# Three interleaved streams of an attention shifted by a step against each other, and an expert stage with its balancing spread out

## What was changed

In attention, all three engines now weave the tail first and the preparation second. TensorE takes the preparation one level step later than ScalarE and VectorE do; VectorE takes the tail one level step later than TensorE and ScalarE do. The tail goes by one step per level step, and an output part is one step on all engines where it was several. In the experts, the largest logit is turned, reduced and spread by TensorE and VectorE where GpSimd did it; the exponential stands behind the second up group; balancing rounds follow every second group from the fifth on. The first expert (half-experts 0 and 1) is summed without weights, and its sum is weighted in half-expert 2; half-expert 0 has three down banks, and the cleared sums fall away. In `scalar_attention` (not shown but for its weave) the yields are changed as in `tensor_attention`.

```diff
--- before.py
+++ after.py
@@ -52,7 +52,8 @@
 RQ = NF1 // N_PIECE
 RING = 4
 WEAVE_NATURAL = (1, 1, 2, 2, 2, 3, 3, 3, 3, 3, 3, 3, 1)
-WEAVE_TAIL = (2, 2, 1, 1, 1, 1, 1, 1, 1, 1, 1)
+WEAVE_TAIL = (1,)
+LATER = (0,)
 
 
 def shape_constants():
...
@@ -84,13 +85,13 @@
         return self.table.get(name, self.step) if self.table else self.step
 
 
-def woven(main, natural, tail):
+def woven(main, *others):
 
     for k, _ in enumerate(main):
-        for steps, other in ((WEAVE_NATURAL, natural), (WEAVE_TAIL, tail)):
+        for other, steps in others:
             for _ in range(steps[min(k, len(steps) - 1)]):
                 next(other, None)
-    for other in (natural, tail):
+    for other, _ in others:
         for _ in other:
             pass
 
...
                     ins.then_inc(T.sem, T.tick("chunk_state", u, c))
-                    if c % 2:
+                    if c % 2 or c == NCH - 2:
                         yield
                 pe.wait_ge(A.sem, A.at("diagonal_copied", u))
                 for g, c0, n_c, i in Y_PARTS:
...
@@ -407,16 +408,13 @@
                             if c:
                                 ins = pe.matmul(out, states[:, c, h, :], qt[:, hc * CH:(hc + 1) * CH], start=False, stop=True,
                                                 tile_position=(0, r * 64))
-                        if c % 2:
-                            if c == c0 + n_c - 1:
-                                ins.then_inc(T.sem, T.tick("y", u, i))
-                            yield
+                    ins.then_inc(T.sem, T.tick("y", u, i))
                     yield
 
             for _ in natural(0):
                 pass
             for u in range(NU):
-                woven(unit(u), natural(u + 1) if u + 1 < NU else iter(()), tail(u - 1) if u else iter(()))
+                woven(unit(u), (tail(u - 1) if u else iter(()), WEAVE_TAIL), (natural(u + 1) if u + 1 < NU else iter(()), LATER + WEAVE_NATURAL))
             for _ in tail(NU - 1):
                 pass
 
...
@@ -581,11 +579,9 @@
                         ve.wait_ge(T.sem, T.at("chunk_state", u, c))
                         tt(nxt, nxt, ds, ALU.add, "state", u, c)
                     settle()
-                    if c % 2:
+                    if c % 2 or c == NCH - 2:
                         yield
                 for g, c0, n_c, i in Y_PARTS:
-                    for _ in range(n_c // 2):
-                        yield
                     rows, cols, n = slice(0, 64 + HD), slice(c0 * CH, (c0 + n_c) * CH), n_c * CH
                     ve.wait_ge(A.sem, A.at("y_high", u, i))
                     tt(yl[rows, g, cols], sum_bank("y_low", u, i)[rows, 0:n], yh[rows, g, cols].bitcast(F32), ALU.subtract, "y_low", u, i)
...
@@ -604,7 +600,7 @@
                 pass
             totals(0)
             for u in range(NU):
-                woven(unit(u), natural(u + 1) if u + 1 < NU else iter(()), tail(u - 1) if u else iter(()))
+                woven(unit(u), (tail(u - 1) if u else iter(()), LATER + WEAVE_TAIL), (natural(u + 1) if u + 1 < NU else iter(()), WEAVE_NATURAL))
             for _ in tail(NU - 1):
                 pass
 
...
@@ -703,7 +697,7 @@
             for _ in natural(0):
                 pass
             for u in range(NU):
-                woven(unit(u), natural(u + 1) if u + 1 < NU else iter(()), tail(u - 1) if u else iter(()))
+                woven(unit(u), (tail(u - 1) if u else iter(()), WEAVE_TAIL), (natural(u + 1) if u + 1 < NU else iter(()), WEAVE_NATURAL))
             for _ in tail(NU - 1):
                 pass
 
...
@@ -984,6 +978,17 @@
         def tile_of(u, n):
             return u * NTT + n
 
+        def down_bank(u, n, t):
+
+            return bank[4 + ((n * PT + t) % 3 if u == 0 else t)]
+
+        FIRST_SUM, EVERY = 4, 2
+
+        def sum_after(g):
+
+            step, off = divmod(g - FIRST_SUM, EVERY)
+            return step if off == 0 and 0 <= step < SINKHORN else None
+
         def tensor_experts():
             for n in range(NTT):
                 for k in range(KD):
...
                                 is_transpose=True, start=True, stop=True)
             ins.then_inc(T.sem, T.tick("logits_turned"))
-            balanced = 0
+            def between(g):
+                if g == 0:
+                    pe.wait_ge(V.sem, V.at("row_max"))
+                    pe.matmul(bank[6][0:1, 0:P], small[:, 7:8], ident[:, :], is_transpose=True, start=True, stop=True).then_inc(
+                        T.sem, T.tick("max_turned"))
+                if g == 1:
+                    pe.wait_ge(V.sem, V.at("max"))
+                    pe.matmul(bank[6][:, P:P + 1], ones[0:1, :], small[0:1, 8:9], start=True, stop=True).then_inc(T.sem, T.tick("max_spread"))
+                if sum_after(g) is not None:
+                    pe.wait_ge(V.sem, V.at("column_sums", sum_after(g)))
+                    pe.matmul(bank[7][:, 256:256 + E], ones[:, :], colv[:, :], start=True, stop=True).then_inc(
+                        T.sem, T.tick("column_sums", sum_after(g)))
+
+            group = 0
             for u in range(HALVES):
                 i = u % 2
                 pe.wait_ge(A.sem, A.at("expert_split", u))
...
@@ -1012,23 +1030,30 @@
                                 ins = three(bank[f][:, :], W1h[i][:, k, f * P:(f + 1) * P], W1l[i][:, k, f * P:(f + 1) * P],
                                             x_tile(n)[:, 0, k, :], x_tile(n)[:, 1, k, :], k == 0, k == KD - 1)
                             ins.then_inc(T.sem, T.tick("up", u, n, f))
-                            if balanced < SINKHORN:
-                                pe.wait_ge(V.sem, V.at("column_sums", balanced))
-                                pe.matmul(bank[7][:, 256:256 + E], ones[:, :], colv[:, :], start=True, stop=True).then_inc(
-                                    T.sem, T.tick("column_sums", balanced))
-                                balanced += 1
+                            between(group)
+                            group += 1
                     else:
                         pe.wait_ge(V.sem, V.at("hidden_low", u, n, NFH - 1))
                         for t in range(PT):
                             ts = slice(t * P, (t + 1) * P)
-                            if u or n:
+                            if u == 0:
+                                if n * PT + t >= 3:
+                                    pe.wait_ge(V.sem, V.at("added", 0, *divmod(n * PT + t - 3, PT)))
+                                elif t == 2:
+                                    pe.wait_ge(A.sem, A.at("exponential"))
+                            elif u == 1 and n == 0:
+                                if t < 3:
+                                    pe.wait_ge(V.sem, V.at("added", 0, NTT - 1, t + 1))
+                                else:
+                                    pe.wait_ge(V.sem, V.at("balanced"))
+                            else:
                                 pe.wait_ge(V.sem, V.at("added", *divmod(tile_of(u, n) - 1, NTT), t))
-                            elif t == 3:
-                                pe.wait_ge(V.sem, V.at("balanced"))
                             for f in range(NFH):
-                                ins = three(bank[4 + t][:, 0:D], Hh[hb][:, f, ts], Hl[hb][:, f, ts], W2h[i][:, f, :], W2l[i][:, f, :],
+                                ins = three(down_bank(u, n, t)[:, 0:D], Hh[hb][:, f, ts], Hl[hb][:, f, ts], W2h[i][:, f, :], W2l[i][:, f, :],
                                             f == 0, f == NFH - 1)
                             ins.then_inc(T.sem, T.tick("down", u, n, t))
+                            between(group)
+                            group += 1
 
         def vector_experts():
             def settled(ins, *name):
...
@@ -1046,8 +1071,11 @@
                 lg = bank[7][:, 0:NT * E]
                 ve.wait_ge(T.sem, T.at("logits_turned"))
                 ve.reduce_max(small[:, 7:8], lg, AX_X).then_inc(V.sem, V.tick("row_max"))
+                yield
+                ve.wait_ge(T.sem, T.at("max_turned"))
+                ve.reduce_max(small[0:1, 8:9], bank[6][0:1, 0:P], AX_X).then_inc(V.sem, V.tick("max"))
+                yield
                 ve.wait_ge(A.sem, A.at("exponential"))
-                ve.wait_ge(G.sem, G.at("acc_cleared"))
                 for step in range(SINKHORN):
                     settled(ve.reduce_sum(rowv[:, :], Pw[:, :, :], AX_X))
                     settled(ve.tensor_scalar(rowv[:, :], rowv[:, :], EPS_SUM, None, ALU.add))
...
@@ -1065,22 +1093,39 @@
             split(0)
             balancing = balance()
             next(balancing)
+            group = 0
+
+            def between(g):
+                if g == 0 or g == FIRST_SUM - 2 or sum_after(g) is not None:
+                    next(balancing, None)
+
             for u in range(HALVES):
                 e = u // 2
                 for what, n in up_tiles():
                     hb = n % 2
                     if what == "up":
                         for f in range(NFH):
```

(39 more changed lines are left out.)

## The computation

```python
def _attn_ref(q, k, v, a_re, a_im):            # (4, 8, 768, 48) each
    ...
    mag = np.sqrt(a_re * a_re + a_im * a_im)
    scale = np.minimum(mag, 0.999) / (mag + 1e-06)
    a_re_n, a_im_n = (a_re * scale, a_im * scale)
    ...
    for t in range(S):
        ar, ai = (a_re_n[:, :, t, :, None], a_im_n[:, :, t, :, None])
        new_re = ar * S_re - ai * S_im
        new_im = ar * S_im + ai * S_re
        kv = np.einsum('bhd,bhe->bhde', k[:, :, t], v[:, :, t])
        S_re, S_im = (new_re + kv, new_im)
        y[:, :, t] = np.einsum('bhd,bhde->bhe', q[:, :, t], S_re)
    ...

def _moe2_ref(x, w_gate, w1, w2):              # (3072, 384), E = 8 experts, F = 1024
    logits = x @ w_gate
    logits = logits - logits.max()
    P = np.exp(logits)
    for _ in range(8):
        P /= P.sum(1, keepdims=True) + 1e-09
        P /= P.sum(0, keepdims=True) + 1e-09
        P *= N / E
    out = np.zeros((N, D), dtype=np.float32)
    for e in range(E):
        h = np.maximum(x @ w1[e], 0.0)
        ye = h @ w2[e]
        out += P[:, e:e + 1] * ye
    ...
```

## Baseline

| what | value |
|---|---|
| median of 3 runs | 2941.44 us (2940.82 to 2942.5) |
| the profiled execution's own time | 2940.09 us |
| its span in the trace | 2938.8 us |
| TensorE busy | 2448.5 us (83%) |
| VectorE busy | 1618.7 us (55%) |
| ScalarE busy | 900.9 us (31%) |
| GpSimd busy | 258.0 us (9%) |

### Profiler output for the unedited kernel

One profiled execution on the slowest core, in us unless ns is written; L12 is line 12 of the kernel. 1 busy time (PEld: TensorE's weight loads), 2 busy tenths in 40 slices (PEclk: granted clock), 3 DMA queues, 4 the chain that ended last, 5 costly groups with the idle time before them and its releaser, 6 DMA issues.

```text
span 2938.8 us, 49949 instructions
## 1 busy us (share of the span) xinstructions
PE 2448.5 (83%) x22046; PEld 2160.4 (74%) x22046; DVE 1618.7 (55%) x2473; ACT 900.9 (31%) x1421; POOL 258.0 (9%) x199
## 2 busy tenths in 40 slices
PE   1365355455477999998999999999999999999999
PEld 1254344344375888866998999899999999999998
DVE  7877877878757988865333333333333333333333
ACT  3143133224227988871112111211111111111111
POOL 0000000000004666550000000000000000000000
PEclk8566666666668999999999999999999999999999
DMA  2001101201115000001000000000000000000001
GB/s 73 4 34 58 44 16 58 79 2 58 37 51 174 1 1 1 1 22 43 1 22 22 2 21 22 22 1 22 22 22 1 22 22 22 1 22 22 1 11 54
DMA packets 62279, 82.02 MB, mean 28 GB/s; under 512 B 27504, under 2 KB 44144, under 8 KB 62064
## 3 DMA queue, kind: packets, MB, share of 16 engines
q1 hardware_dynamic: 62064, 78.83, 8.3%
HBM read 64.67 MB, written 14.16 MB: 27 GB/s over the span
## 4 chain that ended last, share of the span: by engine, by line
PE 68%; DVE 2%; ACT 1%; issue 1%; DMA 1%; POOL 0%; SPq 0%; ACTq 0%; DVEq 0%; POOLq 0%
PE bank L801 22%; PE bank L803 22%; PE bank L802 22%; PE bank L355 1%; DVE KQ L425 0%; PE bank L391 0%; PE bank L368 0%; PE bank L406 0%; DMA Wg<-in_moe_w_gate 0%; POOL gl L937 0%; DVE W L425 0%; ACT AT L616 0%; PE bank L307 0%; PE bank L408 0%; DMA entry<-in_moe_w_out 0%
## 5 line engine op out<-in xcount | busy, mean ns | idle before, releaser
L1114 ACT ACTIVATE Hh<-bank 128x512 fp32r<-128x512 f32 x384 | 229.7, 598 | 1314.9 <-PE bank L803 1314.9
L1076 DVE SCALAR_TENSOR_TENSOR Hl<-bank,Hh 128x512 fp32r<-128x512 f32 x384 | 265.6, 692 | 520.5 <-ACT Hh L1114 520.2
L1082 DVE SCALAR_TENSOR_TENSOR acc<-bank,Pw,acc 128x384 f32<-128x384 f32 x384 | 237.2, 618 | 506.6 <-PE bank L803 506.6
L803 PE MATMUL bank<-W2h,Hl 128*128 128x384 f32 x1536 | 514.1, 335 | 0.0
L801 PE MATMUL bank<-W2h,Hh 128*128 128x384 f32 x1536 | 514.0, 335 | 0.0
L802 PE MATMUL bank<-W2l,Hh 128*128 128x384 f32 x1536 | 513.6, 334 | 0.0
L803 PE MATMUL bank<-x_rest,W1l 128*128 128x512 f32 x960 | 374.8, 390 | 0.0
L802 PE MATMUL bank<-x_rest,W1h 128*128 128x512 f32 x960 | 374.6, 390 | 0.0
L801 PE MATMUL bank<-x_rest,W1h 128*128 128x512 f32 x960 | 373.9, 389 | 0.0
L801 PEld LDWEIGHTS bank<-W2h,Hh 128*128 128x128 f32 x1536 | 288.3, 188 | 3.1
L802 PEld LDWEIGHTS bank<-W2l,Hh 128*128 128x128 f32 x1536 | 288.3, 188 | 3.1
(11 more groups left out here) (160 smaller groups left out, 3610.1 us busy)
## 6 DMA issues: line engine op xcount, KB each, us to landing
entry<-in_moe_w SPq DMA_DIRECT2D x32, 768.0 KB, 5.5
x_rest<-x_store SPq DMA_DIRECT2D x10, 768.0 KB, 8.0
entry<-in_a_re SPq DMA_DIRECT2D x8, 576.0 KB, 3.9
entry<-in_a_im SPq DMA_DIRECT2D x8, 576.0 KB, 5.0
entry<-in_q SPq DMA_DIRECT2D x8, 576.0 KB, 6.6
K<-in_k SPq DMA_DIRECT2D x8, 576.0 KB, 7.7
Vs<-in_v SPq DMA_DIRECT2D x8, 576.0 KB, 6.2
x_store<-yh SPq DMA_DIRECT2D x16, 288.0 KB, 3.4
```

The costliest lines, as they stand in the source:

```text
L803: return pe.matmul(out, al, bh, start=False, stop=last)
L1076: ve.scalar_tensor_tensor(out=Hl[hb][:, f, :], in0=bank[f][:, :], scalar=0.0, in1=Hh[hb][:, f, :].bitcast(F32), op0=ALU.max, op1=ALU.subtr ...
L1082: ve.scalar_tensor_tensor(out=row, in0=bank[4 + t][:, 0:D], scalar=Pw[:, n * PT + t, e:e + 1], in1=row, op0=ALU.mult, op1=ALU.add).then_in ...
L1114: ac.activation(Hh[hb][:, f, :], bank[f][:, :], ACT.Relu).then_inc(A.sem, A.tick("hidden_high", u, n, f))
```

## Measured

The edit saved 2.5% of the run time.

The changed kernel takes 2867.01 us (median of 4 runs, 2863.68 to 2869.19) against 2941.73 us in the same comparison: a ratio of 0.9745, 95% interval 0.9728 to 0.9762, or 74.7 us less. Its profiled execution has a span of 2867.9 us, 70.9 us less than before.

A forecast was written before the change was run, and what follows sets the result against it. VectorE was taken to set attention's pace (80.61 of 100 us busy), the rest mostly TensorE answering late. 2941 less 56 (attention) less 17 (experts' start) gave 2868 us, between 2828 and 2912 with 8 chances in 10.

The forecast's parts named there:

- the attention's whole gain, 56 us: Attention: three VectorE stalls gone, 11.8 us, some 4 given back by TensorE; 8 us in each of 7 units.
- 3.58 us for a chunk state asked for too early: Attention, VectorE: one wait per unit for a chunk state, expected gone once the tail's states get a step of lead.
- The later tail on VectorE: Attention: gives the tail's states a step of lead, so that VectorE's 3.58 us stall goes.
- denser tail steps: Attention, TensorE: they give back some 4 us of the 11.8 us of stalls removed.
- The later preparation on TensorE: Attention: next blocks go ahead of the preparation's transpose, still in time for VectorE; its 4.21 and 3.98 us stalls go.
- 17 us expected: Experts' start: exponent off GpSimd (7.01 us issue gap), balancing spread; about 15 us idle time and 2 us slow clock saved.
- clearing the sums on GpSimd: Experts: the cleared sums were said to be off the path; no gain was set for them.
- The weighting of the first expert's sum: Third half-expert: goes to VectorE, said to have two thirds of its time free there; no cost set.
- The other side: Attention: output parts and last q, k transposes pile up before blocks; VectorE loses some 8 us more per unit, 2980 us.

## Looking back

### Why the prediction was right in its time and wrong in its account

**The main cause is the slower pace of the tail, together with its place ahead of the preparation, and not the two shifts** (TensorE's preparation and VectorE's tail, each one level step later than on the other engines). The prediction put the attention's whole gain, 56 us, down to the lead that these shifts give. With no shift the kernel took 2858.88 us, faster than with both (2867.01 us). Put back from there, each alone, the old pace (two tail steps in each of the first two level steps) cost 39.6 us and the old order (preparation first) 21.1 us. Their sum, 60.7 us, is nearly the 65 us by which the attention without shifts beats the one before. No run has both put back at once, so that they add up is not shown, and for the other 4 us (the whole output parts, the interplay) there was no run either.

**Pace.** At two steps per level step VectorE asked for chunk states and outputs in the same step in which TensorE and ScalarE had to make them; at the start of a unit it stood for 7.8 us in all, 1.65 us at one step per level step, and from one unit's totals to the next one's it took 101.2 us as a mean instead of 95.3. The prediction saw such a stall, 3.58 us for a chunk state asked for too early, but put its end down to the later tail. That step failed: the first step of VectorE's tail is empty, so one step at a time already gives the lead of a level step. Some 2.2 of the 3.58 us were ScalarE's order: with the old pace and the tail first the wait was 1.39 us.

**The later tail on VectorE was to help and does harm.** With it taken back alone, the kernel fell to 2844.46 us, 22.5 us faster. States and outputs share two PSUM banks, and TensorE, which the program lets go on only when VectorE has emptied one, waited 63 us (28.4 + 18.5 + 16.2) for them in seven units; the next level's blocks waited behind. VectorE lost less than that: it stood 6.2 us instead of 3.82 for the first blocks of a unit, 2.4 us in each, and the last unit took 86.1 us instead of 76.2. The prediction set 4 us a unit for "denser tail steps", and looked for their cost in TensorE's work, not in the banks.

**Order.** With the preparation first again on all engines, and no shift, a unit took 99.0 us instead of 95.3. Most of this, 2.2 us, came by ScalarE: it had 2.4 us of preparation ahead of its copies of the turned k, TensorE waited for these, and VectorE stood 3.85 us for the unit's first blocks instead of 1.65. Another 1.2 us came by TensorE, which works its matmuls off in order: output products with ready inputs stood behind a transpose that waited 8.38 us for VectorE, and held up the level's blocks by 1.9 us when it ended. The trace thus agrees with the Trainium skill, "PSUM — Partial Sum Buffer", section "Engine vs sequencer instructions", by which matmuls start and complete in program order. In the kernel before, such products stood behind both transposes, 1.9 us each. With the tail first and its new steps, the two stalls at the transposes fell from 4.21 and 3.98 us to 2.30 and 2.07 without any shift. The prediction read the whole 8.2 us a unit as the work of the transposes' place; it missed that nearly half of it was output products, and had nothing of ScalarE's order.

**The later preparation on TensorE** was to bring 8.2 us in each of 7 units. It takes both stalls away, and is worth 16.0 us (with the shift put back, 2882.98 us), or 14.4 without the tail's shift. Without shifts only 4.4 us a unit were left at the transposes, and a part of them comes back at the next unit's start: there the wait for the first blocks is 3.82 us with this shift alone and 1.65 with none. TensorE, with the last transposes of q and k a step later, begins these blocks 3.28 us after VectorE's totals begin instead of 0.73. So a unit gains 1.6 us (93.7 against 95.3); the first unit, beside which no tail runs, gains 5.4 (89.9 against 95.3).

**The sum held by luck: the errors cancelled.** Expected for the attention were 56 us from the two shifts; measured were 65 from order and pace, less 8 that the shifts cost together: 57.

**Experts: 17 us expected, 17.0 measured.** From the logits' transposes to the end the trace went from 1618.6 to 1601.6 us; TensorE's idle time in the first 30 us fell from 11.87 to 0.82 us, and its mean granted clock there rose from 0.77 to 0.94. Half of it, 8.5 us, is the spreading: with a round behind every group the trace took 1610.1 us, and TensorE waited 7.0 us in seven waits for column sums, against 13.9 before and none in the changed kernel. The other half is what remains for the new way to the exponential and the rest. One step was wrong here, too: clearing the sums on GpSimd was said to be off the path, but the chain of waits before has it, 2.66 us between the logits' transposes and the gap of 7.01 us ahead of the reduction on GpSimd (VectorE's row maximum, which the reduction needs too, was there 2.0 us before the clearing ended). The weighting of the first expert's sum, in the third half-expert, shows on VectorE alone, which is busy 42.77 of 100 us there; TensorE is busy all 100.

**The other side**, outputs and transposes piling up ahead of a unit's blocks, was real but small: the waits there grew from 3.7 to 6.2 us a unit, and were more than paid for. With the preparation's shift alone they are 3.82 us; the rest comes with the later tail.

### What to carry to other kernels

When several streams are woven on engines that work their instructions off in order, set for each result a gap of a step between maker and taker, but no longer than the buffers between them allow: with two banks, one more step of delay made the maker wait. On an engine that waits for another in one stream, issue the streams whose inputs are ready first, and on every engine issue first what another engine stands for. And when a change has several parts, a total that comes out as predicted says nothing of the parts: here one of them cost 22.5 us under a right sum.

### What the runs showed that was not expected

A shift of one level step in one stream on one engine moved the time by 22.5 us, with the same matmuls and vector operations. The kernel with the preparation's shift alone, at 2844.46 us, is the fastest of all that were run; VectorE is then busy 89 to 90 of 100 us in the attention. And in the last unit, which has no preparation beside it, the later tail on VectorE cost most: from its totals (`TOT<-MT`) to the last store of the attention the trace has 79.1 us before, 86.1 after, 83.1 with the later tail alone, 76.2 with the later preparation alone, and 75.9 with neither shift.
